# Clustered attention: turning q and k before they are split into high and low parts, nine maxima pieces instead of twelve, and a new instruction order

## The diff under test

q and k of one head are loaded side by side and turned together as f32 (6 transposes of 128 x 128 instead of 12). ScalarE copies the turned tile as the high part, VectorE subtracts it from the same PSUM tile to get the low part, and six DMAs a head place the parts where the products read them. The maxima come in 9 pieces a head (six of 512 columns, three of two times 256). ScalarE evacuates the q and k masks in one instruction with a scale per partition, and a DMA moves the k mask. The bound on v comes from sums of magnitudes made by ScalarE (absolute values) and GpSimd (three additions a quarter) instead of four VectorE reductions with absolute value. All engines have a new order, with a written-out beginning and end.

```diff
-    raw = [sb(f"qk_raw{i}", [P, 2, T * D], F32) for i in range(NB)]
-    natq = sb("q_features", [P, T, 2 * D], F32R)
-    natk = sb("k_features", [P, T, 2 * D], F32R)
+    raw = [sb(f"qk_raw{i}", [P, T, 2, D], F32) for i in range(NB)]
+    hiT = [sb(f"qk_hi{i}", [P, S], F32R) for i in range(2)]
+    loT = [sb(f"qk_lo{i}", [P, S], F32R) for i in range(2)]
...
+                sp.dma_start(raw[r][:, :, 0, :], qd[h]).then_inc(loaded[r], 16)
+                if h > 0:
+                    sp.dma_start(raw[r][:, :, 1, :], kd[h]).then_inc(loaded[r], 16)
+
+            def place(h):
...
+                sp.dma_start(QB[r][0:D, :].bitcast(F32), hiT[h % 2][0:D, :].bitcast(F32)).then_inc(hi_placed[r], 16)
+                sp.dma_start(KB[r][0:D, :].bitcast(F32), hiT[h % 2][D:2 * D, :].bitcast(F32)).then_inc(hi_placed[r], 16)
+                sp.dma_start(QA[r][0:D, :].bitcast(F32), hiT[h % 2][0:D, :].bitcast(F32)).then_inc(pairs_placed[r], 16)
+                sp.dma_start(KA[r][D:2 * D, :].bitcast(F32), hiT[h % 2][D:2 * D, :].bitcast(F32)).then_inc(pairs_placed[r], 16)
+                sp.dma_start(QA[r][D:2 * D, :].bitcast(F32), loT[h % 2][0:D, :].bitcast(F32)).then_inc(pairs_placed[r], 16)
+                sp.dma_start(KA[r][0:D, :].bitcast(F32), loT[h % 2][D:2 * D, :].bitcast(F32)).then_inc(pairs_placed[r], 16)
...
+            def place_mask(h):
+
+                if not live(h) or h == 0:
+                    return
+                left(sp, "b", h)
+                sp.dma_start(KB[h % NB][D:ROWS_MASK, :].bitcast(F32), QB[h % NB][ROWS_MASK:ROWS_MASK + 2 * C, :].bitcast(F32)).then_inc(k_mask_in[h % NB], 16)
...
-            def hi(h):
-                if not live(h):
-                    return
-                r = h % NB
-                act.wait_ge(loaded[r], 32 * (h // NB) + 32)
-                if h > 0:
-                    b, n = use("a", h - 1, 3)
-                    act.wait_ge(turned[b], n + 1)
-                nc.scalar.activation(natq[:, :, 0:D], raw[r][:, 0, :].rearrange("p (t d) -> p t d", d=D), ACT.Copy).then_inc(hi_done, 1)
-                nc.scalar.activation(natk[:, :, D:2 * D], raw[r][:, 1, :].rearrange("p (t d) -> p t d", d=D), ACT.Copy).then_inc(hi_done, 1)
-
...
+            def hi(h, n):
+                if not live(h):
+                    return
+                b, m = use("a", h, n)
+                act.wait_ge(turned[b], m + 1)
+                if h > 1 and n == 0:
+
+                    act.wait_ge(logits_done, 2 * h - 2)
+                    act.wait_ge(hi_placed[(h - 2) % NB], 32 * ((h - 2) // NB) + 32)
+                    act.wait_ge(pairs_placed[(h - 2) % NB], 64 * ((h - 2) // NB) + 64)
+                nc.scalar.activation(hiT[h % 2][:, n * HALF:(n + 1) * HALF], turn[b][:, 0:HALF], ACT.Copy).then_inc(hi_done, 1)
...
+                nc.scalar.activation(QB[h % NB][D:D + 4 * C, :], turn_h[b][4 * C:8 * C, 0:S], ACT.Copy,
+                                     scale=mask_scale[4 * C:8 * C, 0:1]).then_inc(turn_free[b], 1)
...
+            def v_absolute(n):
+
+                act.wait_ge(v_loaded[n], 16)
+                wait(act, v_halved, 3 * n - 2)
+                for i in range(2):
+                    at = n * VQ + i * VQ // 2
+                    nc.scalar.activation(v_abs[i], v_all[:, at:at + VQ // 2], ACT.Abs).then_inc(v_abs_done, 1)
...
-            def lo(h, n):
-                if not live(h):
-                    return
-                nat, at, hi = ((natq, D, 0), (natk, 0, D))[n]
-                pool.wait_ge(hi_done, 2 * h + n + 1)
-                nc.gpsimd.tensor_tensor(nat[:, :, at:at + D], raw[h % NB][:, n, :].rearrange("p (t d) -> p t d", d=D),
-                                        nat[:, :, hi:hi + D].bitcast(F32), ALU.subtract).then_inc(lo_done, 1)
...
+            def v_topmost(n):
+
+                pool.wait_ge(v_abs_done, 2 * n + 2)
+                link = link_from(pool, v_halved, 3 * n)
+                halves = lambda a: (a[:, 0, :], a[:, 1, :])
+                link(nc.gpsimd.tensor_tensor(v_half, v_abs[0], v_abs[1], ALU.add))
+                link(nc.gpsimd.tensor_tensor(v_quarter, *halves(v_half.rearrange("p (a n) -> p a n", a=2)), ALU.add))
+                nc.gpsimd.tensor_tensor(v_eighths[n], *halves(v_quarter.rearrange("p (a n) -> p a n", a=2)), ALU.add).then_inc(v_halved, 1)
...
-            def v_topmost(n):
-                dve.wait_ge(v_loaded[n], 16)
-                nc.vector.tensor_reduce(v_top[:, n:n + 1], v_all[:, n * VQ:(n + 1) * VQ], AX.X, ALU.max,
-                                        apply_absolute_value=True).then_inc(v_topped, 1)
...
+            def lo(h, n):
+                if not live(h):
+                    return
+                dve.wait_ge(hi_done, 2 * h + n + 1)
+                b, _ = use("a", h, n)
+                nc.vector.tensor_tensor(loT[h % 2][:, n * HALF:(n + 1) * HALF], turn[b][:, 0:HALF],
+                                        hiT[h % 2][:, n * HALF:(n + 1) * HALF].bitcast(F32), ALU.subtract).then_inc(turn_free[b], 1)
...
             def v_widest():
-                dve.wait_ge(v_topped, QUARTERS)
-                link = link_from(dve, v_topped, QUARTERS)
-                link(nc.vector.tensor_reduce(v_top[:, 4:5], v_top[:, 0:QUARTERS], AX.X, ALU.max))
+                dve.wait_ge(v_halved, 3 * QUARTERS)
+                for n, a in enumerate((o_attn, o_mean)):
+                    nc.vector.tensor_reduce(v_top[:, n:n + 1], a[:].rearrange("p t d -> p (t d)"), AX.X, ALU.max).then_inc(v_topped, 1)
+                dve.wait_ge(v_topped, 2)
+                link = link_from(dve, v_topped, 2)
...
+                nc.vector.tensor_tensor(maskb[:, :, 4 * C:5 * C], lg_of[:, :, 0, :], wide(topt_of[:, :, 0], T), ALU.is_equal).then_inc(mask_steps, 1)
+                nc.vector.tensor_tensor(maskb[:, :, 6 * C:7 * C], lg_of[:, :, 1, :], wide(topt_of[:, :, 1], T), ALU.not_equal).then_inc(mask_steps, 1)
...
+            def first_k_mask():
+                b, m = use("b", 0)
                 dve.wait_ge(turned[b], m + 1)
-                nc.vector.tensor_copy(KB[h % NB][D:ROWS_MASK, :], turn_h[b][2 * C:4 * C, 0:S]).then_inc(masks_in, 1)
...
             def maximum(h, *parts):
                 if not live(h):
                     return
                 for u in parts:
                     b, m = use("x", h, u)
+                    t, part = 2 * (u // 3), u % 3
                     dve.wait_ge(turned[b], m + 1)
-                    nc.vector.tensor_reduce(mh[:, u // 2, u % 2:u % 2 + 1], turn[b][:, 0:HALF], AX.X, ALU.max).then_inc(turn_free[b], 1)
+                    if part == 1:
+                        ins = nc.vector.tensor_reduce(mh[:, t:t + 2, 1], turn[b][:, 0:2 * REST].rearrange("p (t n) -> p t n", t=2), AX.X, ALU.max)
+                    else:
+                        ins = nc.vector.tensor_reduce(mh[:, t + part // 2, 0:1], turn[b][:, 0:WIDE], AX.X, ALU.max)
...
+            def begin():
+                lo(0, 0)
+                lo(0, 1)
+                place_centroids()
+                lo(1, 0)
+                lo(1, 1)
+                masks(0)
+                first_k_mask()
+                v_widest()
+                lo(2, 0)
+                masks(1)
+                maximum(0, 0, 1, 2, 3, 4, 5, 6, 7, 8)
+                chain(0)
+                lo(2, 1)
+                v_power()
+                masks(2)
+                maximum(1, 0, 1, 2, 3, 4, 5, 6, 7, 8)
+                chain(1)
+                lo(3, 0)
+                lo(3, 1)
+                maximum(2, 0, 1, 2, 3)
+                masks(3)
+                maximum(2, 4)
+                out(0)
+                maximum(2, 5, 6, 7, 8)
...
             def turn_a(h, n):
-                if not live(h):
-                    return
-                if n % 2 == 0:
-                    pe.wait_ge(lo_done, 2 * h + n // 2 + 1)
-                nat = natq if n < 2 else natk
+
+                if not live(h):
+                    return
+                r = h % NB
+                if h == 0 and n == 0:
+                    pe.wait_ge(consts, CONSTS)
+                    pe.wait_ge(made, ahead.MADE)
+                pe.wait_ge(loaded[r], 32 * (h // NB) + 32)
                 b, _ = use("a", h, n)
                 bank_free(pe, "a", h, n)
                 for t in range(T // 2):
-                    ins = nc.tensor.transpose(turn[b][0:2 * D, t * P:(t + 1) * P], nat[:, T // 2 * (n % 2) + t, :].bitcast(F32), ident[:])
+                    ins = nc.tensor.transpose(turn[b][:, t * P:(t + 1) * P], raw[r][:, n * T // 2 + t, :, :].rearrange("p a d -> p (a d)"), ident[:])
                 ins.then_inc(turned[b], 1)
...
-                for t in range(T * of_k, T * (of_k + 1)):
-                    src = (KA if of_k else QA)[r]
-                    m = nc.tensor.matmul(lgp[:, t * 2 * C:(t + 1) * 2 * C], src[:, (t % T) * P:(t % T + 1) * P],
-                                         CC[:, h, :, :].rearrange("p c a -> p (c a)"), start=True, stop=True)
-                if of_k:
```

(269 more changed lines are left out.)

547 lines of the change are left out of this document (192 added, 355 removed), and 4 rows, old and new, of the table FIRST_TURNS.

## What the kernel has to compute

```python
q_n = q / (np.linalg.norm(q, axis=-1, keepdims=True) + 1e-06)
...
q_assign = np.argmax(np.einsum('bhsd,hcd->bhsc', q_n, c_n), axis=-1)
k_assign = np.argmax(np.einsum('bhsd,hcd->bhsc', k_n, c_n), axis=-1)
mask = q_assign[:, :, :, None] == k_assign[:, :, None, :]
scores = scale * np.matmul(q, k.transpose(0, 1, 3, 2))
scores = np.where(mask, scores, -1000000000.0)
scores = scores - np.max(scores, axis=-1, keepdims=True)
attn = np.exp(scores)
attn = attn / (np.sum(attn, axis=-1, keepdims=True) + 1e-09)
return np.matmul(attn, v).astype(np.float32)
```

## Where the time went without the edit

| what | value |
|---|---|
| median of three runs | 676.64 us |
| the profiled execution, its span | 674.7 us |
| TensorE busy over the span | 648.3 us (96%) |
| VectorE / ScalarE / GpSimd busy over the span | 430.1 / 403.1 / 297.8 us |
| first score matmul of head 0 starts | 27.67 us |
| steps of one head each in the middle of the attention | 14.67 us apart |

### Its profile

The page is one execution under the profiler, slowest core; times in us unless marked ns, Lnnn a source line. Parts: engine busy times, 40 slices in busy tenths (PEclk is TensorE's granted clock), DMA queues, the critical chain, the costliest instruction groups (busy, mean ns, idle before and its releaser), DMA issues.

```text
span 674.7 us, 14649 instructions
## 1 busy us (share of the span) xinstructions
PE 648.3 (96%) x5432; PEld 535.1 (79%) x5442; DVE 430.1 (64%) x852; ACT 403.1 (60%) x603; POOL 297.8 (44%) x288
## 2 busy tenths in 40 slices
PE   8889999999999988989999999898999999999995
PEld 5568888888888876569999999554888888788884
DVE  7878888888888866775265454566375365834711
ACT  5568999999999976423333403142367467754722
POOL 4258999998999982022132222101221322422212
PEclk9999999999999999999999999998999999999998
DMA  9301122111112266929679984381726735880111
GB/s 283 96 1 49 49 64 80 49 49 49 48 50 72 51 225 228 395 58 323 227 260 327 344 323 160 117 336 33 280 82 234 281 103 225 298 292 23 37 45 32
DMA packets 46077, 105.89 MB, mean 157 GB/s; under 512 B 5539, under 2 KB 11683, under 8 KB 46016
## 3 DMA queue, kind: packets, MB, share of 16 engines
q1 hardware_dynamic: 38464, 87.65, 37.4%
q0 software_dynamic: 4624, 12.70, 5.7%
q10 hardware_dynamic: 2928, 4.72, 2.1%
HBM read 87.64 MB, written 13.37 MB: 150 GB/s over the span
## 4 chain that ended last, share of the span: by engine, by line
PE 53%; DVE 3%; DMA 2%; issue 1%; ACT 0%; POOL 0%; ACTq 0%; POOLq 0%; DVEq 0%
PE hT_ps_layer L1529 11%; PE y_ps_layer L1589 4%; PE y_ps_layer L1586 4%; PE hT_ps_layer L1565 4%; PE hT_ps_layer L1572 4%; PE y_ps_layer L1581 4%; PE hT_ps_layer L1566 4%; PE y_ps_layer L1540 3%; PE y_ps_layer L1544 3%; PE y_ps_layer L1547 2%; PE x_turn_layer L1515 2%; PE hT_ps_layer L1466 1%; PE rank_ps_layer L1553 1%; DMA x<-x_mid 1%; PE count_ps_layer L1553 1%
## 5 line engine op out<-in xcount | busy, mean ns | idle before, releaser
L441 POOL TENSOR_TENSOR probs_lo<-probs,probs_hi 128x768 f16<-128x768 f32 x89 | 146.2, 1650 | 33.8 <-ACT probs_hi L356 31.7
L568 DVE TENSOR_REDUCE max_halves<-turn 128x1 f32<-128x384 f32 x180 | 94.7, 553 | 32.0 <-PE turn L732 30.3
L348 ACT ACTIVATE probs<-scores 128x768 f32<-128x768 f32 x96 | 79.9, 832 | 11.3 <-PE scores L760 11.2
L356 ACT ACTIVATE probs_hi<-scores 128x768 f16<-128x768 f32 x96 | 80.2, 836 | 1.2 <-PE pv L784 0.9
L1529 PEld LDWEIGHTS hT_ps_layer<-xT_layer,w 128*128 128x128 f32 x640 | 73.0, 192 | 0.9 <-DVE xT_layer L1358 0.2
L1529 PE MATMUL hT_ps_layer<-xT_layer,w 128*128 128x128 f32 x640 | 73.1, 275 | 0.0
L1175 ACT ACTIVATE w_hi<-w 128x1024 fp32r<-128x1024 f32 x64 | 62.5, 1047 | 15.3 <-issue 13.6
L732 PE MATMUL turn<-kB,qB 96*128 96x384 f32 x180 | 68.6, 402 | 1.9 <-DVE max_halves L568 1.6
L1658 POOL DMA_INDIRECT out_dram<-x,y_token_layer x17 | 23.3, 1369 | 99.9 <-ACT x L1203 99.9
L1180 ACT ACTIVATE hT_hi_layer<-hT_ps_layer 128x512 fp32r<-128x512 f32 x20 | 11.9, 597 | 82.7 <-PE hT_ps_layer L1529 82.7
L1408 DVE TENSOR_TENSOR xT_lo_layer<-rank_ps_layer,xT_hi_layer 128x512 fp32r<-128x512 f32 x16 | 11.1, 692 | 74.0 <-ACT xT_hi_layer L1196 71.3
(11 more groups left out here) (259 smaller groups left out, 1535.6 us busy)
## 6 DMA issues: line engine op xcount, KB each, us to landing
w<-in_moe_w_dram SPq DMA_DIRECT2D x32, 2048.0 KB, 10.8
w<-in_v_dram ACTq DMA_DIRECT2D x4, 768.0 KB, 7.1
qk_raw<-in_q_dram SPq DMA_DIRECT2D x16, 192.0 KB, 3.2
qk_raw<-in_k_dram SPq DMA_DIRECT2D x16, 192.0 KB, 3.0
qB<-qA SPq DMA_DIRECT2D x16, 192.0 KB, 2.8
kB<-kA SPq DMA_DIRECT2D x16, 192.0 KB, 3.2
x_src<-x SPq DMA_DIRECT2D x2, 1536.0 KB, 16.2
x_mid<-x SPq DMA_DIRECT2D x2, 1536.0 KB, 18.2
```

What stands on the lines that cost most here:

```text
L348: nc.scalar.activation(probs[slot][:].rearrange("p (n c) -> p n c", n=2), sc[kt % 2][:, :, 0:HALF], ACT.Exp, scale=SCALE).then_inc(probs_r ...
L356: nc.scalar.activation(p_hi[slot][:].rearrange("p (n c) -> p n c", n=2), sc[kt % 2][:, :, 0:HALF], ACT.Exp, scale=SCALE).then_inc(probs_re ...
L441: nc.gpsimd.tensor_tensor(p_lo[slot][:], probs[slot][:], p_hi[slot][:], ALU.subtract).then_inc(p_lo_pool, 1)
L568: nc.vector.tensor_reduce(mh[:, u // 2, u % 2:u % 2 + 1], turn[b][:, 0:HALF], AX.X, ALU.max).then_inc(turn_free[b], 1)
```

## Measured

Change in run time: +0.37%.

The changed kernel takes 678.62 us (median of 8 runs, 677.74 to 680.27) against 676.40 us before (8 runs, 674.55 to 677.49). The ratio is 1.0037 with a 95% interval of 1.0024 to 1.0050: it is slower by about 0.4%.

What follows compares the result with a forecast made beforehand. TensorE was taken to bound the middle of the attention. Steady steps 8 us less, the end 2 us less and the beginning 5 us more gave about 5 us less: 671.5 us, range 663 to 680 us.

Steps and rivals of the forecast that it cites:

- The steady steps: Middle of the attention: six transposes a head fewer save 0.6 us in each of 13 steps, 8 us less.
- no other engine takes over: Middle of the attention: ScalarE and GpSimd each lose about 2 us a head, VectorE stays near its old load.
- The end: Last two heads of the attention: less ScalarE work gives back some 2 us.
- The beginning: Before the steady steps: VectorE waits for GpSimd's sums for v before head 0's maxima; 5 us more at the steps' start.
- The sums' own length: Beginning, GpSimd: additions for v take 3.5 us a quarter, 14 us in all.
- The start: Beginning, GpSimd: the sums for v start near 11 us, when the first absolute values are there.
- The way from the sums to the first scores: Beginning: sums end near 25 us, first score matmul of head 0, before at 27.67 us, comes near 37 us.
- What is regained: Before the steady steps: VectorE has fewer long reductions left, so only 5 us more remain at their start.
- The way to the other side: GpSimd chain delays first steady step 10 us, stalls leave 0.3 us gain a step: about 681 us; slower by over 0.5%: 0.22.

## Looking back

### Why the prediction was wrong

**The main cause.** The kernel became slower because its beginning grew (head 0 came 21.88 us later than before, head 2 still 14.15 us), more than the steady steps and the end gave back. Two waits in the engines' written orders made it grow. VectorE had to take the bound on v from GpSimd's sums before it could go on to head 0's maxima, and stood 13.39 us for it, with TensorE 14.96 us behind it (before the change it combined the bound behind head 0's maxima); and ScalarE, which feeds those sums, stood 5.96 us at the high part of head 2, whose buffer was waiting for a placing DMA. With the bound moved out of head 0's way on VectorE and TensorE the kernel took 672.51 us instead of 678.62, and with a third pair of buffers for the high and low parts as well 666.92 us, 1.4% below the kernel before. Head 2, which had been 14.15 us late, was then 0.75 us early (62.75 us against 63.50), while the steady steps stayed as they were (13.98 us against 13.96).

**The steady steps: right, as far as the sum goes.** The forecast was that TensorE bounds the middle, that six transposes fewer save 0.6 us a head, and that no other engine takes over: 8 us. The step fell from 14.67 to 13.96 us, and between the maxima of heads 2 and 13 the lateness shrank from 14.15 to 6.42 us, by 7.7 us. TensorE stayed busy for 16.94 of 17 us. That the transposes alone make the 0.70 us was not tried; fewer maxima pieces fell into the same step. ScalarE and GpSimd were forecast to lose about 2 us a head each; by their busy time in the 17 us stretches they lost some 1.4 and 1.7 us (estimates).

**The end: right, a little small.** The forecast was 2 us back; from the maxima of head 13 to the last addition of the attention the lateness shrank by 6.42 - 3.03 = 3.4 us. That less work of ScalarE is the reason, as forecast, was not tried.

**The beginning: the step that failed.** The forecast counted 5 us more at the start of the steady steps; head 2 was 14.15 us late. The mechanism was named before the result: GpSimd's sums of magnitudes of v, VectorE waiting for them ahead of head 0's maxima. It was mis-sized: the first scores of head 0 were expected near 37 us and came at 50.01. The sums' own length was right too, estimated at 3.5 us a quarter and 14 us in all: in the changed kernel the first quarter ran from 14.79 to the start of the second at 18.35 us, and with the high part of head 2 moved behind all four quarters on ScalarE, so that nothing stopped them, the four ran from 15.64 to 29.84 us, 14.2 us. The Trainium skill, page "GPSIMD Engine Reference", section 3.1, gives 4497 ns for an f32 addition of 2048 columns, about 2.2 ns a column; the trace agrees, with 1.80 us for 768, 2.3 ns a column. Four things were mis-sized:

- The start. The first sum was expected near 11 us and began at 14.79 us. The centroids landed later, at 7.33 us by VectorE's first use of them (3.78 us before the change), and the second head's transposes stood behind theirs on TensorE. Loading them first moved VectorE's use to 4.66 us and the first sum to 13.93 us, but left the third quarter at 27.22 us and the end of the wait at 34.34 us, so this was not what cost the time.
- The stop in the middle. That ScalarE would meet a placing DMA between the second and the third quarter was not seen. GpSimd stood 5.31 us for it, and the sums ended at 34.31 us, not near 25. With the high part of head 2 moved behind all four quarters they ended at 29.84 us, and head 0's maxima came 4.81 us earlier.
- The way from the sums to the first scores. The forecast had 12 us for it (25 to 37 us); it took 15.7 us (34.31 to 50.01). Of these, 2.2 us go to the ten idle matmuls in it, which took 4.49 us at the half clock and 2.33 at the full one.
- What is regained. The forecast let a delay of 10 us of head 0 shrink to 5 us at the steady steps. Head 0 was 21.88 us late and head 2 still 14.15: 7.7 us were given back between the two, more than the 5 us hoped for, but a third of the delay where the forecast had half.

So the sum was 14 - 8 - 3 = 3 us more at the end of the attention, where the forecast had 5 - 8 - 2 = 5 us less. The way to the other side that the prediction named (a beginning 10 us longer, 681 us) had the right half of the story; its other half, stalls in the steady steps, did not happen.

**The clock is a consequence.** After its idle stretch TensorE took 4.49 us for ten idle matmuls that took 2.33 us where it had not stood idle (with the bound moved and the third pair of buffers): the granted clock was 0.50 from 30 to 40 us, the lower of its two levels, 1.2 GHz. The Trainium skill, page "TensorE: Matmul & The Clock Gate", part 1, says that the clock has a half and a full rate and that activity releases the full one; these two figures agree with that. With the wait filled by 64 more idle matmuls the granted clock was 1.00 from 20 to 40 us and head 0 came 2.76 us earlier, yet the kernel took 678.21 us against 678.62.

### What to carry to other kernels

When a change frees the bounding engine in the steady part, read the beginning separately, engine by engine in written order: a result that is needed late (here the scale of v) should not be asked for ahead of work that does not need it, on any engine. Follow the producer of such a result back as well; here the producer's feeder stood behind a buffer that a DMA still had to read. Idle matmuls keep the clock up, but they don't shorten the wait that they fill.

### What was not expected of the hardware

The placing DMAs were slow in the beginning. DMA issues of the first 50 us of the kernel after (tile, queue, count, size, median us to landing):

```profile
qB<-qk_hi SPq DMA_DIRECT2D x3, 192.0 KB, 8.4
kB<-qk_hi SPq DMA_DIRECT2D x3, 192.0 KB, 8.1
```

And of the first 50 us of the kernel before:

```profile
qB<-qA SPq DMA_DIRECT2D x3, 192.0 KB, 3.8
kB<-kA SPq DMA_DIRECT2D x3, 192.0 KB, 4.3
```

Copies of the same size took twice as long while the loads of v and the others of the six were under way (the DMA share is 1.09 and 1.10 in the two stretches from 10 to 30 us; before the change it was 1.07 and 0.28). Over the whole run the pages give them medians of 4.1 and 4.5 us after and 2.8 and 3.2 us before. Whether the smaller pieces of the q and k loads or the greater number of copies does this was not tried.

The time from the last addition of the attention to the end of the span, where both kernels do the same work, differs between the profiled executions of the eight kernels, from 405.8 us (after) to 408.1 us (with the third buffers); it was 407.3 us before. This is why the end of the span is late by 1.6 us where the attention is late by 3.03, and why with the third buffers the attention ends 14.7 us earlier than in the changed kernel (255.74 against 270.47 us) and the span only 12.5. Its cause stays open.
